# Slot inputs on whole row blocks, and a slot network that works by halves of the hidden width

**Profiler page.** How to read it: one execution, slowest core, us unless ns; L and a number is a source line. 1 busy time by engine, 2 the same in 40 slices (tenths; PEclk the granted TensorE clock), 3 DMA queues, 4 the chain that set the end, 5 groups by cost and what they waited for, 6 DMA issues and landing times.

```text
span 327.1 us, 6670 instructions
## 1 busy us (share of the span) xinstructions
PE 277.1 (85%) x2527; PEld 219.1 (67%) x2527; DVE 208.7 (64%) x863; ACT 92.0 (28%) x216; POOL 87.8 (27%) x108
## 2 busy tenths in 40 slices
PE   6999999962324459999989989989999999999991
PEld 3699989961212337877877777777678787765471
DVE  4625287997688867889778888888874100402344
ACT  2322034420000002242242242251342434342432
POOL 6000010000000420335434533632645470504100
PEclk9699999995555559999999999999999999999996
DMA  6999802222004013004013122121133300000207
GB/s 228 414 420 428 360 4 64 66 64 80 3 0 128 19 36 114 16 21 139 22 23 131 26 47 102 35 79 62 37 129 99 90 25 3 11 0 8 71 4 273
DMA packets 15039, 31.72 MB, mean 97 GB/s; under 512 B 2848, under 2 KB 8864, under 8 KB 13984
## 3 DMA queue, kind: packets, MB, share of 16 engines
q1 hardware_dynamic: 11872, 27.98, 23.8%
q0 software_dynamic: 2560, 2.79, 3.3%
q10 hardware_dynamic: 576, 0.52, 0.5%
HBM read 26.28 MB, written 5.01 MB: 96 GB/s over the span
## 4 chain that ended last, share of the span: by engine, by line
PE 60%; DVE 15%; POOL 8%; issue 6%; DMA 6%; ACT 2%; SPq 1%; DVEq 0%; POOLq 0%; ACTq 0%
PE psum L531 15%; PE psum L539 13%; POOL kq_sb L378 8%; PE psum L439 5%; PE psum L426 5%; DMA kq_sb<-x_by_token,tokens 4%; PE psum L558 4%; PE psum L622 3%; PE psum L410 3%; DVE feats L1148 2%; PE psum L703 2%; PE psum L568 2%; DMA kq_sb<-kT 2%; DVE feats L962 2%; DVE x L1061 1%
## 5 line engine op out<-in xcount | busy, mean ns | idle before, releaser
L378 POOL DMA_INDIRECT kq_sb<-x_by_token,tokens x40 | 41.3, 1032 | 109.9 <-DVE tokens L1127 94.4
L844 ACT ACTIVATE v_flat<-psum 128x544 f32<-128x544 f32 x64 | 39.8, 624 | 89.5 <-PE psum L531 89.5
L388 POOL DMA_INDIRECT slot_logits_by_token<-kq_sb,tokens x40 | 40.0, 1001 | 54.7 <-ACT kq_sb L866 44.6
L1148 DVE TENSOR_TENSOR feats<-digit_pad,steps 128x640 bf16<-128x640 int16 (+1 forms) x86 | 43.3, 537 | 0.3
L531 PE MATMUL psum<-kq_sb 128*128 128x272 f32 x128 | 39.3, 422 | 1.5 <-ACT kq_sb L837 0.9
L622 PE MATMUL psum<-mask_pad,feats 128*128 128x32 bf16 (+1 forms) x490 | 22.3, 179 | 20.9 <-DVE feats L1148 18.0
L539 PE MATMUL psum<-v_flat,kq_sb 128*128 128x272 f32 x128 | 38.4, 412 | 0.0
L531 PE MATMUL psum<-kq_sb,v_flat 128*128 128x272 f32 x128 | 37.6, 407 | 0.9 <-ACT kq_sb L887 0.7
L622 PEld LDWEIGHTS psum<-mask_pad,feats 128*128 128x128 bf16 x490 | 19.3, 99 | 27.9 <-DVE feats L1148 12.8
L539 PE MATMUL psum<-v_flat 128*128 128x272 f32 x128 | 37.6, 409 | 0.4 <-ACT v_flat L844 0.4
L962 DVE TENSOR_TENSOR feats<-ab 128x2048 f32<-128x2048 f32 (+1 forms) x10 | 19.6, 1963 | 10.6 <-PE psum L439 6.6
(11 more groups left out here) (236 smaller groups left out, 455.1 us busy)
## 6 DMA issues: line engine op xcount, KB each, us to landing
u_sb<-u SPq DMA_DIRECT2D x8, 1024.0 KB, 18.9
kq_sb<-wts SPq DMA_DIRECT2D x8, 512.0 KB
v_flat<-wts SPq DMA_DIRECT2D x8, 512.0 KB
kq_sb<-kT SPq DMA_DIRECT2D x4, 512.0 KB, 5.8
v_flat<-v SPq DMA_DIRECT2D x4, 512.0 KB, 6.5
kq_sb<-qT SPq DMA_DIRECT2D x4, 512.0 KB, 8.3
x_by_token<-x SPq DMA_DIRECT2D x4, 512.0 KB, 3.2
out<-x SPq DMA_DIRECT2D x6, 256.0 KB, 3.1
```

The lines of the kernel that those rows point to most:

```text
L378: pool.indirect_dma_start(out=xg[0:rows, b, :], out_offset=None, in_=x_dram, in_offset=bass.IndirectOffsetOnAxis(ap=tokens[0:rows, which, ...
L388: pool.indirect_dma_start(out=l2_dram, out_offset=bass.IndirectOffsetOnAxis(ap=tokens[0:rows, which, b:b + 1], axis=0), in_=l2_now[0:rows, ...
L844: act.activation(hT[:, f % 2].rearrange("p (b t) -> p b t", b=2), psum[:, 2 + 2 * (f % 2):4 + 2 * (f % 2), 0:HALF], ACT.Relu)\
L1148: dve.tensor_tensor(above[:, a * P:z * P].rearrange("p (g j c) -> p g j c", j=shape[2], c=side), digit_pad[:, a * side:z * side].rearrange ...
```

**Timings so far.**

| what | value |
| --- | --- |
| median time, 3 runs | 328.48 us |
| profiled execution, its own time | 328.89 us |
| span of the profiled execution | 327.1 us |
| PE (matmul) busy | 277.1 us (85%) |
| PEld (weight load) busy | 219.1 us (67%) |
| DVE (VectorE) busy | 208.7 us (64%) |
| ACT (ScalarE) busy | 92.0 us (28%) |
| POOL (GpSimd) busy | 87.8 us (27%) |
| chain that ended last | PE 60%, DVE 15%, POOL 8%, issue 6%, DMA 6%, ACT 2% |

**Computes.**

```python
def _moe2_ref(x, phi, w1, w2):
    N, D = x.shape          # 4352, 128
    E = w1.shape[0]         # 8 experts, F = 1024
    n_slots = phi.shape[1]  # 32
    S_per_e = n_slots // E  # 4
    logits = x @ phi
    d = np.exp(logits - logits.max(0, keepdims=True))
    d /= d.sum(0, keepdims=True) + 1e-09
    slot_input = (d.T @ x).reshape(E, S_per_e, D)
    for e in range(E):
        h = np.maximum(slot_input[e] @ w1[e], 0.0)
        slot_out[e] = h @ w2[e]
    slot_out = slot_out.reshape(n_slots, D)
    c = np.exp(logits - logits.max(1, keepdims=True))
    c /= c.sum(1, keepdims=True) + 1e-09
    return c @ slot_out
```

**Modification.** The tail block of each turn is summed over 128 rows like the others; GpSimd clears its rows 32 to 127 once, early in the kernel. `ytok` gets a second column of ones, so a matmul has 130 columns. In the slot network both experts of a column group accumulate into one PSUM bank per half of the hidden width (the slot inputs of an expert have zeros in the columns of the other), which leaves one ReLU of 512 columns for each half and eight transposes instead of sixteen. The copies after them take only the four used columns of each expert, into a tile that GpSimd has cleared and that now lies in the place of `x`. The order of the products is by halves.

```diff
-YW = D + 1
+YW = D + 2
...
+            for n, (a, z) in enumerate(((TAIL, 2 * TAIL), (2 * TAIL, P))):
+                pool.wait_ge(S["l2s_zeroed"], 2 + n)
+                pool.memset(ytok[a:z, BLOCKS - 1:TURN_TILES:BLOCKS, 0:D], 0.0).then_inc(S["l2s_zeroed"], 1)
...
             pool.wait_ge(S["x_stored"], 16 * NG)
             gather(0, 1)
+            pool.wait_ge(S["l2s_zeroed"], 4)
+            pool.memset(h2T_flat, 0.0).then_inc(S["h2t_zeroed"], 1)
...
-                    rows, q = rows_of[t % BLOCKS], t % 4
-                    mm = pe.matmul(psum[32 * q:32 * q + SLOTS, bank, 0:YW], l2s[0:rows, t, :], ytok[0:rows, t, :],
+                    q = t % 4
+                    mm = pe.matmul(psum[32 * q:32 * q + SLOTS, bank, 0:YW], l2s[:, t, :], ytok[:, t, :],
...
-            for g in range(2):
-                for half in range(2):
-                    for q in range(4):
-                        mm = pe.matmul(psum[32 * q:32 * q + 32, 2 + 2 * g + half, :], siT[:, 2 * q + g, :],
-                                       u_sb[:, 2 * q + g, half * 512:(half + 1) * 512], start=True, stop=True)
-                mm.then_inc(S["h2_ready"], 1)
...
+            def slot_up(half, g):
+
+                for q in range(4):
+                    mm = pe.matmul(psum[32 * q:32 * q + 32, 2 + half, :], siT[:, 2 * q + g, :],
+                                   u_sb[:, 2 * q + g, half * 512:(half + 1) * 512], start=g == 0, stop=g == 1)
                 if g:
...
+                    mm.then_inc(S["h2_ready"], 1)
+
+            def turn_slots(half):
+
+                pe.wait_ge(S["relu2_ready"], half + 1)
+                for j in range(HALF_CHUNKS):
+                    mm = pe.transpose(psum[:, 6 + half, j * P:(j + 1) * P], h2[:, half, j * P:(j + 1) * P], ident[:])
+                mm.then_inc(S["h2t_ready"], 1)
+
+            def slot_down(first, end):
+
+                pe.wait_ge(S["h2t_copied"], first // HALF_CHUNKS + 1)
+                for f in range(first, end):
+                    for g in range(2):
+                        for q in range(4):
+                            mm = pe.matmul(psum[32 * q:32 * q + 32, 4, 0:D], h2T[:, g, f, q, :],
+                                           u2_sb[:, 2 * q + g, f, :], start=(f, g) == (0, 0),
+                                           stop=(f, g) == (CHUNKS - 1, 1))
+                if end == CHUNKS:
+                    mm.then_inc(S["so_ready"], 1)
+
+            slot_up(0, 0)
+            slot_up(0, 1)
+            slot_up(1, 0)
+            turn_slots(0)
+            slot_up(1, 1)
+            slot_down(0, 2)
+            turn_slots(1)
+            slot_down(2, 4)
+            slot_down(4, CHUNKS)
...
-            for g in range(2):
-                act.wait_ge(S["h2_ready"], g + 1)
-                act.activation(h2[:, g].rearrange("p (b f) -> p b f", b=2), psum[:, 2 + 2 * g:4 + 2 * g, :], ACT.Relu)\
-                    .then_inc(S["relu2_ready"], 1)
-            for n in range(4):
-                act.wait_ge(S["h2t_ready"], n + 1)
-                act.copy(h2T[:, n // 2, (n % 2) * 4:(n % 2) * 4 + 4].rearrange("p f q s -> p (f q s)"),
-                         psum[:, (6, 7, 0, 1)[n], :]).then_inc(S["h2t_copied"], 1)
+
+            def relu_slots(half):
+                act.wait_ge(S["h2_ready"], half + 1)
+                act.activation(h2[:, half], psum[:, 2 + half, :], ACT.Relu).then_inc(S["relu2_ready"], 1)
+
+            def copy_slots(half):
+                act.wait_ge(S["h2t_ready"], half + 1)
+                turned = psum[:, 6 + half, :].rearrange("p (k s) -> p k s", s=SLOTS)
+                at_row = half * HALF_CHUNKS * 4
+                for g in range(2):
+                    ins = act.copy(h2T_slots[:, g, at_row:at_row + HALF_CHUNKS * 4],
+                                   turned[:, :, g * SPE:(g + 1) * SPE])
+                ins.then_inc(S["h2t_copied"], 1)
+
+            act.wait_ge(S["h2t_zeroed"], 1)
+            relu_slots(0)
+            copy_slots(0)
+            relu_slots(1)
+            copy_slots(1)
```

More of the change, by code:

```diff
@@ L229, in build @@
         hT = v_flat[:, 0:2 * CAP].rearrange("p (b t) -> p b t", t=CAP)
-        h2 = v_flat[:, 0:2 * FF].rearrange("p (g f) -> p g f", g=2)
-        h2T = v_flat[:, 2 * FF:4 * FF].rearrange("p (g f q s) -> p g f q s", g=2, f=CHUNKS, q=4)
+        h2 = v_flat[:, 0:FF].rearrange("p (h f) -> p h f", h=2)
         u2_sb = u_sb[:, :, FF:2 * FF].rearrange("p e (c d) -> p e c d", d=D)
         o_sb = x
+        h2T_flat = x[:].rearrange("p t d -> p (t d)")[:, 0:2 * (FF + SPE)]
+        h2T = h2T_flat[:, 0:2 * FF].rearrange("p (g f q s) -> p g f q s", g=2, f=CHUNKS, q=4)
+        h2T_slots = h2T_flat.rearrange("p (g w) -> p g w", g=2)[:, :, 0:FF]\
+            .rearrange("p g (k s) -> p g k s", s=SLOTS)[:, :, :, 0:SPE]
         names = ("loaded_w loaded_wg warm_ready sit_zeroed kvt_ready kvt_copied shares_ready shares_copied "
-                 "share_ready h2t_ready h2t_copied so8_ready zeroed consts vone_ready ab_ready "
+                 "share_ready h2t_zeroed h2t_ready h2t_copied so8_ready zeroed consts vone_ready ab_ready "
                  "ab_copied feats_ready kv_ready kvz_zeroed kvz_ready feats_used qt_ready qt_copied num_ready "
@@ L734, in _ @@
                 .then_inc(S["sit_summed"], 1)
-            pe.matmul(psum[:, 1, 0:1], rel[:], si_part[:, D:YW], start=True, stop=True).then_inc(S["sums_ready"], 1)
+            pe.matmul(psum[:, 1, 0:YW - D], rel[:], si_part[:, D:YW], start=True, stop=True).then_inc(S["sums_ready"], 1)
             keep_warm(7, 3)
@@ L739, in _ @@
             pe.wait_ge(S["loaded_u"], 16 * EXPERTS)
-            for g in range(2):
-                for half in range(2):
-                    for q in range(4):
-                        mm = pe.matmul(psum[32 * q:32 * q + 32, 2 + 2 * g + half, :], siT[:, 2 * q + g, :],
-                                       u_sb[:, 2 * q + g, half * 512:(half + 1) * 512], start=True, stop=True)
-                mm.then_inc(S["h2_ready"], 1)
-            for g in range(2):
-                pe.wait_ge(S["relu2_ready"], g + 1)
-                if g:
[L749 to L764, removed]
+            def slot_up(half, g):
+                for q in range(4):
+                    mm = pe.matmul(psum[32 * q:32 * q + 32, 2 + half, :], siT[:, 2 * q + g, :],
+                                   u_sb[:, 2 * q + g, half * 512:(half + 1) * 512], start=g == 0, stop=g == 1)
+                if g:
+                    mm.then_inc(S["h2_ready"], 1)
@@ L769, in _ @@
                         pe.wait_ge(S["rexp_ready"], 1 if g == 0 else 2)
-                    mm = pe.transpose(psum[:, 3 + n, j * P:(j + 1) * P],
+                    mm = pe.transpose(psum[:, (3, 5, 2)[n], j * P:(j + 1) * P],
                                       c_quads[:, g].rearrange("p q s -> p (q s)"), ident[:])
@@ L888, in keep_outputs @@
                     .then_inc(S["yt_copied"], 1)
-            act.wait_ge(S["l2s_zeroed"], 2)
+            act.wait_ge(S["l2s_zeroed"], 4)
             copy_rows(0)
@@ L921, in _ @@
                 act.copy(cT[:, quads[0]:quads[-1] + 1, :],
-                         psum[:, 3 + n, 0:len(quads) * P].rearrange("p (g t) -> p g t", t=P))\
+                         psum[:, (3, 5, 2)[n], 0:len(quads) * P].rearrange("p (g t) -> p g t", t=P))\
                     .then_inc(S["c_copied"], 1)
@@ L1400, in _ @@
             dve.wait_ge(S["so_ready"], 1)
-            dve.tensor_copy(so8[:], psum[:, 2, 0:D]).then_inc(S["so8_ready"], 1)
+            dve.tensor_copy(so8[:], psum[:, 4, 0:D]).then_inc(S["so8_ready"], 1)
             dve.wait_ge(S["c_ready"], 1)
```

**Predicted.** TensorE's chain of waits was taken as the bound: 1.6 us from the slot inputs and 1.6 from the slot network make 3.2, of which the returned logits leave 2.3, giving 326.2 us, 8 times in 10 between 325.0 and 327.8.

**Outcome.** New time over old: 0.990, so faster.

The changed kernel takes 326.13 us, the median of 15 runs (323.77 to 327.67), the kernel before 329.14 us over 15 runs of its own (327.11 to 330.9). The ratio is 0.990, 95% interval 0.9872 to 0.9927: faster by about 3 us. The profiled execution has a span of 322.0 us against 327.1 before, 5.1 us less, and not all of that is the change: it is the fastest of the fifteen. Of the 5.1 us, 1.81 lie ahead of the slot inputs and 0.42 behind the scaling of the slot outputs; what made these was not followed up. So this stage is compared from an event of its own: the start of the last output products (line 558 before, 565 after), whose logits the last column maxima wait for.

What follows compares the result with a forecast made beforehand.

Steps and rivals of the forecast that it cites:

- The slow sums: Slot inputs on TensorE: with whole tail blocks, 12 products would fall from 2.05 to 0.73 us, 61 ns each.
- What the slot inputs are worth on the path: TensorE, slot inputs: faster and shorter sums would let the slot network's products start some 1.6 us earlier.
- The transpose of the column maxima: TensorE, after the last column maxima: it would follow the maxima directly instead of waiting until 298.33, saving 0.95 us.
- The step from there to the products that spread the maxima over all rows: TensorE, before the spreading of the column maxima: shorter sums would give about 0.3 us.
- the rest up to the network: TensorE, after the last exponential and before the slot network: shorter sums would give about 0.4 us.
- The slot network: Up to down products: shorter ReLU, eight transposes fewer, waiting and keep-warm products replaced by work, together about 1.6 us.
- the wait for the first ReLU: Slot network: TensorE's exposed wait there would be filled with work, a part of about 1.6 us.
- the warm products: Slot network, between the two down parts: keep-warm products would be replaced by work, a part of about 1.6 us.
- The returned logits: VectorE, before copying the slot outputs: unhastened scatters would make that copy the limit, leaving 2.3 of 3.2 us.
- the way from the reciprocal's end to the scaling: After VectorE's reciprocal: copy of the slot outputs, selection product and scaling, put at 0.95 us.
- The way to lose it: Clearing 2056 columns, 1.9 us, might hold VectorE up; with slow sums unimproved, about 329.5 us; chance of slower 0.05.
- The threat's other half: Slot inputs: the 32-row tail blocks might not cause the slow sums; with VectorE fully held up, about 329.5 us.

**Why the prediction was right.**

The time was forecast at 326.2 us, 2.3 us below 328.48, and came out at 326.13 us, 3.0 us below the 329.14 us of the kernel before in the longer measurement. That the time was met to 0.1 us is luck: the forecast started from a median 0.66 us too low and put the gain 0.7 us too low, and the two cancel. The gain itself was 2.35 us forecast up to the scaling of the slot outputs and 2.87 us in the traces. The main cause of the gain: TensorE's own order set the end through the slot stage, and two stretches of it were shortened, the slot inputs by 1.74 us and the slot network by 1.80 us; of the sum of 3.54 us some 0.67 us was swallowed by the logits that come back from memory, and 2.87 us arrived. With only the new slot inputs the kernel took 0.9942 of the time before, with only the new slot network 0.9943, with both 0.990. The intervals of these ratios are 0.2 to 0.3% to either side, too wide to show the 0.67 us; the traces show it.

**The slow sums came from the 32-row tail blocks: right, and shown.** The argument was that 12 products took 2.05 us where other products of the same four column groups took 61 ns each, and that the tail blocks break the overlap. In the trace of before, four whole blocks are loaded within 0.16 us, then the loading stands 0.20 us, takes one block of 32 rows, and stands 0.20 us again. Three tail blocks among the twelve make six such stops, 1.2 us, and that is what whole blocks took away: their 24 load records run through in 0.60 us and the products in 0.87 us instead of 2.12, where 0.73 had been estimated. Putting the 32 rows back while keeping 130 columns brought 2.13 us; going to 129 columns with whole blocks left 0.87 us and the whole time at 326.08 us. So it is the rows and not the odd width. The product of 32 rows has a quarter of the terms of a whole one and costs more, by the stop on either side of it. Why TensorE stops there no run shows. The Trainium skill, "TensorE: Matmul & The Clock Gate", section "The mechanism", says that weight loads overlap products in flight only where the row group differs; the same section also lets a load that goes to the background weight buffer be pulled ahead. The traces don't agree with the first as it stands: with whole blocks all products use all 128 rows, only the column group changes, and the loads ran ahead of the products (done in 0.60 us, the products in 0.87); where the row extent changed, they stopped.

**What the slot inputs are worth on the path: right in sum, terms slightly off.** The transpose of the column maxima, which had stood behind the sums, now starts right after VectorE's copy. From the output products to that transpose it is 2.70 us instead of 3.61: 0.91 us gained, 0.95 forecast (the two times that the forecast set against each other, 298.33 and 297.29, differ by 1.04). The step from there to the products that spread the maxima over all rows gave 0.31 us (0.3 forecast), the rest up to the network 0.25 us (0.4 forecast). The eight blocks that are summed ahead of the output products gave 0.27 us, and the forecast had left them out. The network starts 1.74 us earlier, 1.6 forecast.

**The slot network: right in size, not in its parts.** It took 8.59 us from its first product to its last in the changed kernel and 10.40 before, 1.81 us less; 1.6 was forecast. The forecast made this up of a ReLU of half the length, eight transposes fewer, the wait for the first ReLU and the warm products. Before, two stretches stood on the chain of waits beside products and transposes. One is the second ReLU, 1.03 us, between the up products and the second eight transposes; the first ReLU ended at 307.29, ahead of the up products' end at 307.92, and the first eight transposes ran under the second. The other is the warm products between the two down parts, 0.76 us on the chain; ScalarE's last copy had ended at 310.96, before the first down part ended at 312.04, so there was nothing left to wait for and they only cost time; the changed kernel has none there, and its granted clock stayed at 1.00. The two stretches make 1.79 us and so the whole gain. The transposes gave nothing: the eight that fell away had not been on the chain, and eight stand on it after as before. (Before, ScalarE's first two copies, for which the first down part waits, took about as long beside them: four took 2.05 us.) In the changed kernel TensorE goes from up products to transposes to the rest of the up products to down products without a stop, since each ReLU, 0.60 us now, and each copy runs under other products.

**The returned logits become the limit: right, and shown.** The forecast was that the returned logits keep their time, since nothing hastens the scatters, and that they swallow about 0.9 us of the sum. They keep their distance to the output products: VectorE starts on their maxima 13.63 us behind before (308.28 - 294.65) and 13.66 us after (306.23 - 292.57). The reciprocal ends 0.39 us sooner, as ScalarE is free sooner (0.3 forecast), and the copy of the slot outputs follows it instead of waiting for TensorE. Loading other numbers in place of the logits before the last scatter took the stretch from 19.55 to 18.86 us, within 0.02 us of the sum of both gains with nothing lost. That settles where the missing 0.67 us went. The gain forecast was 0.52 us short: 0.27 us for the eight early blocks, 0.10 for the reciprocal, and 0.15 for the way from the reciprocal's end to the scaling, which took 0.80 us and had been put at 0.95.

**The way to lose it happened, and cost nothing.** The forecast named the clearing of 2056 columns by GpSimd as the strongest threat, up to 1.9 us if it held VectorE up, with the kernel at 329.5 us if the sums gained nothing either. (That price doesn't follow from its own terms: 328.48 and 1.9 less the 1.6 of the slot network make 328.8.) It did hold VectorE up: a conversion of 34 columns took 1.61 us instead of 0.18. But the held operation came just ahead of a wait for TensorE of 2.39 us, which shrank to 0.84, so the stall went into slack. This shows in every trace that has the clearing (waits of 0.84 to 0.97 us) and is absent where it is not made (0.18 us for the operation, 2.55 us for the wait, with the slot inputs alone). From the start of the first turn's gathers to the operation behind that wait it is 12.98 us before and 12.86 us in the changed kernel. The Trainium skill, "SBUF — State Buffer", section "Who interferes with whom", says that GpSimd and a VectorE instruction in a two-port mode lock each other out for a whole instruction, while one with two inputs in SBUF isn't held by a GpSimd instruction that only writes. The trace fits both and proves neither: the conversion, with one input, was held until the clearing ended, but no row tells the mode it ran in; and the addition with two inputs in SBUF that ran into the clearing took 0.25 us, as before, but began 0.03 us ahead of it. The threat's other half, that the tail blocks were not the cause of the slow sums, did not come true.

**What to carry to other kernels.**

Where small matmuls on several column groups overlap, look at the weight loads: an idle of 0.20 us on both sides of a block with fewer rows is the sign, seen here, that it breaks the overlap. Padding that block with zeros to the full rows made twelve products 1.2 us faster here. Warm products cost their full time where the result they fill the wait for is already there: 0.76 us here. When two gains lie on one engine's order, time each alone and look for the path beside it; here it took 0.67 us of 3.54 back.

**What was not expected.**

A product over 32 rows was dearer than one over 128: its neighbours paid two stops of 0.20 us. The clearing by GpSimd stretched one small VectorE operation from 0.18 to 1.61 us. And a VectorE operation of two columns in the slot stage took 0.44 to 0.48 us in all traces of changed kernels and 0.23 us in the one of before; it ended within 0.04 us of the end of a scatter's issue on GpSimd each time. That is all the traces show, and what decides whether it is held was not tried. With the slot inputs alone this operation stands on the chain that ended last, 0.2 us longer than in the kernel before, which is enough for the rest of the sums to have given 0.25 and not 0.4 us. Executions of one kernel also differ by some 4 us (323.77 to 327.67), and the six traces differ nearly as much before the slot stage starts: the gathers of the first turn start between 108.44 and 111.65 us in them, in the kernel before at 109.84.
